# The rational stage of an attention, expert and MLP kernel: where the numerator is finished, and how PSUM is shared out

### What is the reference?

```
x = attention(q, k, v)           # 2 x 8 heads, 768 x 64, sinks and a window of 128
x = moe(x, ...)                  # 1536 rows of 512, 8 experts, top 1, with a skip
h = x @ w_in                     # 1536 x 512 @ 512 x 2048
P = a[0] + a[1]*h + a[2]*h*h + a[3]*h*h*h
Q = 1.0 + abs(b[0])*abs(h) + abs(b[1])*h*h
out = (P / (Q + 1e-6)) @ w_out   # 1536 x 2048 @ 2048 x 512
```

### What does the change do?

The `line` operation of ACT and its buffers go. DVE finishes the numerator itself with two fused operations: h = a1*h + g, written in place over h in its PSUM bank, and then g = (h + a0) * (1/den). A bank of h is so in use until the chunk's g is ready, and there are three of them; PE's inner(n+3) waits for `g_ready` of chunk n. In exchange there is one transpose bank; each transpose waits for the `x_lo` of the tile before it, and the schedule is wider: `turn(i)` = 1, 4, 7, 10 and `prepare(i)` = 3, 6, 9, 12. At the very start the four tiles use the three h banks and the transpose bank, so they wait for no one. DVE does `x_lo` behind its chunk's work. The rounds are written out in full on all engines. DVE waits for the coefficients once at its start.

```diff
@@ -1012,15 +1012,15 @@
     WARM_GATHER, WARM_SPLIT = 10, 2
     LAG_G = 1
     DEEP = 4
-    TURN = 4
+    HB = 3
 
     def turn(i):
 
-        return TURN + i % 2 + (LAG + 1) * (i // 2)
+        return 1 + 3 * i
 
     def prepare(i):
 
-        return turn(i) + LAG
+        return turn(i) + LAG - 1
 
     assert ROUNDS * MT == z.TT and ROUNDS >= 2 and MT == 4 and prepare(MT - 1) < C - LAG
     with ExitStack() as ctx:
@@ -1043,14 +1043,13 @@
         den_bias = sb("den_bias", [P, 1])
         side = [sb(f"side{i}", [P, NT]) for i in range(2)]
         square = [sb(f"square{i}", [P, NT]) for i in range(2)]
-        line = [sb(f"line{i}", [P, NT]) for i in range(2)]
         g = [sb(f"g{i}", [P, NT]) for i in range(DEEP)]
         den = [sb(f"den{i}", [P, NT]) for i in range(DEEP)]
         g_hi = [sb(f"g_hi{i}", [P, NT], F32R) for i in range(2)]
         g_lo = [sb(f"g_lo{i}", [P, NT], F32R) for i in range(2)]
 
-        h_ps = [ps(f"moe2_h_ps{i}", [P, NT]) for i in range(2)]
-        t_ps = [ps(f"x2T_ps{i}", [P, z.KD, P]) for i in range(2)]
+        h_ps = [ps(f"moe2_h_ps{i}", [P, NT]) for i in range(HB)]
+        t_ps = ps("x2T_ps", [P, z.KD, P])
         o_ps = [ps(f"o_ps{i}", [P, z.D]) for i in range(MT)]
 
         bias_ready = sem("bias_ready")
@@ -1090,16 +1088,20 @@
 
             return x2[:, i, :] if i < 2 else den[i][:]
 
-        def rounds(eng, body):
-
-            body(0, True, False)
-            with eng.Fori(1, ROUNDS - 1) as m:
-                body(m, False, False)
-            body(ROUNDS - 1, False, True)
+        def rounds(body):
+
+            for m in range(ROUNDS):
+                body(m, m == 0, m == ROUNDS - 1)
 
         def of_round(tensor, m):
 
-            return tensor[:, bass.ds(m % 2, 1)].rearrange("p o k t -> p (o k) t")
+            return tensor[:, m % 2]
+
+        def turned(m, i):
+
+            if m == 0 and i < HB:
+                return h_ps[i][:].rearrange("p (k t) -> p k t", k=z.KD)
+            return t_ps[:]
 
         def tiles_of(buffer):
 
@@ -1188,18 +1191,22 @@
                     rows = x2[:, i % 2, :]
                     pe.wait_ge(rows_gathered[i % 2], ((m - 1) * (MT // 2) + i // 2 + 1) * 16)
 
-                if i >= 2:
-                    pe.wait_ge(x_lo_ready, n - 1)
+                if m > 0:
+                    pe.wait_ge(x_lo_ready, n)
                 for k in range(z.KD):
-                    mm = pe.transpose(t_ps[i % 2][:, k, :], rows[:, k * P:(k + 1) * P], keep.ident[:])
+                    mm = pe.transpose(turned(m, i)[:, k, :], rows[:, k * P:(k + 1) * P], keep.ident[:])
                 mm.then_inc(x2T_done, 1)
 
-            def inner(m, c, free):
+            def inner(m, c):
+                bank = m * C + c
                 if c == 0:
                     pe.wait_ge(x_hi_ready, (m + 1) * MT)
-                if free:
-
-                    pe.wait_ge(line_ready, m * C + c - 1)
+                if bank < HB:
+
+                    pe.wait_ge(x_lo_ready, bank + 1)
+                else:
+
+                    pe.wait_ge(g_ready, bank - HB + 1)
                 f = slice(c * P, (c + 1) * P)
                 hi, lo = of_round(x_hi, m), of_round(x_lo, m)
                 parts = [(keep.w_in_hi, hi), (keep.w_in_lo, hi), (keep.w_in_hi, lo)]
@@ -1207,7 +1214,7 @@
                     if c == 0 and x is lo:
                         pe.wait_ge(x_lo_ready, (m + 1) * MT)
                     for k in range(z.KD):
-                        mm = pe.matmul(h_ps[c % 2][:], w[:, k, f], x[:, k, :], start=n == 0 and k == 0,
+                        mm = pe.matmul(h_ps[bank % HB][:], w[:, k, f], x[:, k, :], start=n == 0 and k == 0,
                                        stop=n == len(parts) - 1 and k == z.KD - 1)
                 mm.then_inc(h_done, 1)
 
@@ -1273,8 +1280,9 @@
                 if c >= 2 or not first:
 
                     act.wait_ge(num2_ready, n - 1)
-                act.activation(square[par][:], h_ps[par][:], ACT.Square).then_inc(square_ready, 1)
-                act.activation(side[par][:], h_ps[par][:], ACT.Abs, scale=b(0)).then_inc(side_ready, 1)
+                h = h_ps[n % HB][:]
+                act.activation(square[par][:], h, ACT.Square).then_inc(square_ready, 1)
+                act.activation(side[par][:], h, ACT.Abs, scale=b(0)).then_inc(side_ready, 1)
                 if c >= DEEP or not first:
 
                     act.wait_ge(g_lo_ready, n + 1 - DEEP)
@@ -1284,11 +1292,7 @@
 
                     for i in range(OB):
                         finish(m - 1, i)
-                act.activation(g[d][:], h_ps[par][:], ACT.Identity, bias=a(2), scale=a(3)).then_inc(num1_ready, 1)
-                if c >= 2 or not first:
-
-                    act.wait_ge(num_ready, n - 1)
-                act.activation(line[par][:], h_ps[par][:], ACT.Identity, bias=a(0), scale=a(1)).then_inc(line_ready, 1)
+                act.activation(g[d][:], h, ACT.Identity, bias=a(2), scale=a(3)).then_inc(num1_ready, 1)
                 if c == LAG - 1 and not first:
 
                     for i in range(OB, MT):
@@ -1354,21 +1358,22 @@
                     if first and c % 2 == 0:
                         dve.wait_ge(w_hi_ready, c + 1)
                         nc.vector.tensor_tensor(w_lo[:, c, :], w_raw[0][:], w_hi[:, c, :].bitcast(F32), ALU.subtract).then_inc(w_lo_ready[0], 1)
+                    h = h_ps[n % HB][:]
+                    dve.wait_ge(den_ready, n + 1)
+                    nc.vector.reciprocal(den[d][:], den[d][:]).then_inc(inv_ready, 1)
+                    dve.wait_ge(num2_ready, n + 1)
+                    nc.vector.scalar_tensor_tensor(out=h, in0=h, scalar=a(1), in1=g[d][:], op0=ALU.mult, op1=ALU.add).then_inc(num_ready, 1)
+                    dve.wait_ge(inv_ready, n + 1)
+                    dve.wait_ge(num_ready, n + 1)
+                    nc.vector.scalar_tensor_tensor(out=g[d][:], in0=h, scalar=a(0), in1=den[d][:], op0=ALU.add, op1=ALU.mult).then_inc(g_ready, 1)
                     for i in range(MT):
                         if not last and c == prepare(i):
                             low_x(m + 1, i)
-                    dve.wait_ge(den_ready, n + 1)
-                    nc.vector.reciprocal(den[d][:], den[d][:]).then_inc(inv_ready, 1)
-                    dve.wait_ge(num2_ready, n + 1)
-                    dve.wait_ge(line_ready, n + 1)
-                    nc.vector.tensor_tensor(g[d][:], g[d][:], line[c % 2][:], ALU.add).then_inc(num_ready, 1)
-                    dve.wait_ge(inv_ready, n + 1)
-                    dve.wait_ge(num_ready, n + 1)
-                    nc.vector.tensor_tensor(g[d][:], g[d][:], den[d][:], ALU.mult).then_inc(g_ready, 1)
-
+
+            dve.wait_ge(coef_loaded, 16)
             for i in range(MT):
                 low_x(0, i)
-            rounds(dve, body)
+            rounds(body)
 
 
 def program(nc, q, k, v, w_route, w1, w2, w_in, w_out, coef, out, n_sink, window):
...
```

More of the change, by code:

```diff
@@ L1075, in rational @@
         num2_ready = sem("num2_ready")
-        line_ready = sem("line_ready")
         num_ready = sem("num_ready")
@@ L1120, in _ @@
                 sp.dma_start(w_raw[c % 2][:], w_out[c * P:(c + 1) * P, :]).then_inc(raw_loaded[c % 2], 16)
-            with sp.Fori(0, ROUNDS) as m:
+            for m in range(ROUNDS):
                 for i in range(MT):
-                    sp.wait_ge(o_copied, m * MT + i + 1)
-                    sp.dma_start(out[bass.ds((m * MT + i) * P, P), :], o_sb[i % OB][:]).then_inc(o_stored[i % OB], 16)
+                    t = m * MT + i
+                    sp.wait_ge(o_copied, t + 1)
+                    sp.dma_start(out[t * P:(t + 1) * P, :], o_sb[i % OB][:]).then_inc(o_stored[i % OB], 16)
             for i, stored in enumerate(o_stored):
@@ L1130, in find @@
             def find(m):
-                pool.tensor_copy(place[:], keep.row[:, bass.ds(m * MT, MT)]).then_inc(placed, 1)
+                pool.tensor_copy(place[:], keep.row[:, m * MT:(m + 1) * MT]).then_inc(placed, 1)
                 pool.wait_ge(placed, m)
@@ L1176, in _ @@
                                         bounds_check=rows_dram.shape[0] - 1, oob_is_err=False).then_inc(first_gathered[i], 16)
-            rounds(pool, body)
+            rounds(body)
         @block.tensor
@@ L1242, in body @@
                     if c + LAG < C:
-                        inner(m, c + LAG, True)
+                        inner(m, c + LAG)
                     elif not last:
-                        inner(m + 1, c + LAG - C, True)
+                        inner(m + 1, c + LAG - C)
                     for i in range(MT):
@@ L1255, in _ @@
             for c in range(LAG):
-                inner(0, c, c >= 2)
-            rounds(pe, body)
+                inner(0, c)
+            rounds(body)
         @block.scalar
@@ L1263, in high_x @@
                 act.wait_ge(x2T_done, m * MT + i + 1)
-                act.activation(of_round(x_hi, m)[:, :, i * P:(i + 1) * P], t_ps[i % 2][:], ACT.Copy).then_inc(x_hi_ready, 1)
```

(5 more changed lines are left out.)

### Where does the old version spend its time?

How to read it: one execution, slowest core, us unless ns; L and a number is a source line. 1 busy time by engine, 2 the same in 40 slices (tenths; PEclk the granted TensorE clock), 3 DMA queues, 4 the chain that set the end, 5 groups by cost and what they waited for, 6 DMA issues and landing times. The chain is left out here.

```text
span 665.0 us, 9671 instructions
## 1 busy us (share of the span) xinstructions
PE 572.1 (86%) x3152; PEld 480.0 (72%) x3153; DVE 494.8 (74%) x471; ACT 335.1 (50%) x663; POOL 338.6 (51%) x245
## 2 busy tenths in 40 slices
PE   5678688798967999999687897989699999899985
PEld 5667577686957999999575675666588866688763
DVE  2698898974261426445239999899998999999994
ACT  2555546454601333345055575665756656755662
POOL 3453443400012664553126887668677666677763
PEclk9589989799977999999889999999899999999998
DMA  8773729800962859996122112100201000100001
GB/s 166 157 154 79 160 42 255 335 0 1 372 245 81 306 204 352 398 402 267 47 96 64 32 48 63 33 32 17 80 1 32 1 0 1 63 1 0 1 0 63
DMA packets 37782, 77.33 MB, mean 116 GB/s; under 512 B 3120, under 2 KB 14384, under 8 KB 37744
## 3 DMA queue, kind: packets, MB, share of 16 engines
q1 hardware_dynamic: 33616, 64.79, 31.5%
q0 software_dynamic: 2832, 9.70, 4.5%
q10 hardware_dynamic: 1296, 2.36, 0.9%
HBM read 63.21 MB, written 13.63 MB: 116 GB/s over the span
## 5 line engine op out<-in xcount | busy, mean ns | idle before, releaser
L1361 DVE RECIPROCAL den<-den 128x512 f32<-128x512 f32 x48 | 160.3, 3341 | 5.1 <-POOL den L1151 5.1
L1210 PE MATMUL moe_h_ps<-x_hi,work 128*128 128x512 f32 x384 | 101.4, 407 | 11.3 <-ACT line L1291 10.8
L1210 PEld LDWEIGHTS moe_h_ps<-x_hi,work 128*128 128x128 f32 x384 | 71.0, 190 | 37.4 <-ACT line L1291 20.2
L1229 PE MATMUL o_ps<-w_out_hi,g_hi 128*128 128x512 f32 x192 | 80.3, 418 | 19.8 <-ACT g_hi L1308 11.5
L1144 POOL TENSOR_TENSOR g_lo<-g,g_hi 128x512 fp32r<-128x512 f32 x48 | 62.0, 1291 | 63.2 <-ACT g_hi L1308 63.1
L1308 ACT ACTIVATE g_hi<-g 128x512 fp32r<-128x512 f32 x48 | 30.3, 632 | 117.2 <-DVE g L1367 117.2
L1151 POOL TENSOR_TENSOR den<-den,side 128x512 f32<-128x512 f32 x48 | 61.9, 1289 | 35.5 <-ACT den L1282 35.3
L1153 POOL TENSOR_TENSOR g<-g,square 128x512 f32<-128x512 f32 x48 | 77.9, 1623 | 1.0 <-ACT g L1287 0.8
L1230 PE MATMUL o_ps<-w_out_lo,g_hi 128*128 128x512 f32 x192 | 76.5, 398 | 0.0
L1367 DVE TENSOR_TENSOR g<-g,den 128x512 f32<-128x512 f32 x48 | 69.1, 1439 | 5.0
L863 PEld LDWEIGHTS h_ps<-xT,w_sb 128*128 128x128 f32 x576 | 67.6, 197 | 2.0 <-issue 1.4
(11 more groups left out here) (163 smaller groups left out, 1076.0 us busy)
## 6 DMA issues: line engine op xcount, KB each, us to landing
w_raw<-in_w SPq DMA_DIRECT2D x32, 512.0 KB, 6.6
w_sb<-in_w SPq DMA_DIRECT2D x8, 2048.0 KB, 11.2
k_raw<-in_k SPq DMA_DIRECT2D x16, 384.0 KB, 7.3
q_raw<-in_q SPq DMA_DIRECT2D x16, 384.0 KB, 10.1
rows_dram<-zero_rows SPq DMA_DIRECT2D x1, 4864.0 KB, 19.0
w_in_raw<-in_w_in POOLq DMA_DIRECT2D x8, 512.0 KB, 6.1
w_out_raw<-in_w_out SPq DMA_DIRECT2D x16, 256.0 KB, 2.6
v_sb<-in_v SPq DMA_DIRECT2D x4, 768.0 KB
```

What stands on the lines that cost most here:

```text
L1210: mm = pe.matmul(h_ps[c % 2][:], w[:, k, f], x[:, k, :], start=n == 0 and k == 0, stop=n == len(parts) - 1 and k == z.KD - 1)
L1229: pe.matmul(o_ps[i][:], g_hi[c % 2][:, tok(i)], w_hi[:, c, :], start=c == 0, stop=False)
L1361: nc.vector.reciprocal(den[d][:], den[d][:]).then_inc(inv_ready, 1)
```

### How long did it take before?

| what | value |
|---|---|
| median of three runs | 667.9 us |
| profiled execution, first to last instruction (span) | 665.0 us |
| time around the span: median less span | 2.9 us |
| busy share of the span: PE, DVE, ACT, POOL | 86%, 74%, 50%, 51% |
| DVE reciprocal (L1361), 48 times | 160.3 us |
| DVE add (L1364), 48 times | 64.6 us |
| DVE multiply (L1367), 48 times | 69.1 us |
| ACT `line` (L1291), 48 times | 37.7 us |
| mean granted TensorE clock | 0.951 of full speed |

### What was predicted before the run?

DVE bound the kernel, PE next: first g at 351.4, 45 PE pairs 250.9, last outers 8.4, transposes 2.8 make 613.5; end waits give 614.9, tail 619.3, 3 us allowance 622.3, 2.9 around the span 625.2 us; range 618 to 639.

### Did it help?

Change in run time: -5.5%.

The changed kernel takes 631.5 us in the median of four runs (630.4 to 632.0), the kernel before 667.8 beside it: ratio 0.9452, 95% interval 0.9435 to 0.9469. 625.2 was forecast, in a range of 618 to 639. The span fell from 665.0 to 629.8 us. The changed file's lines: 1217 inner; 1236, 1237, 1230 outer; 1363 reciprocal; 1365, 1368 the two fused operations; 1360 VectorE's w_out split; 1154, 1156, 1147 POOL's den, g, g_lo.

The account below looks back on a forecast made before the run.

Parts of the forecast that it names:

- DVE bound at 6.05, PE next at 5.575: Rational stage: DVE sets the pace at 6.05 us a chunk before the change; PE's inner and outer pair, 5.575, is next.
- The fused operations: DVE's two fused operations, one operand in PSUM: 0.72 us each, making DVE's chunk 4.74 us against 6.05.
- Three h banks with 5.7 us spare: Inner start to its g takes 11.0 us; PE returns to the bank after 16.7, so the wait costs nothing.
- The end: Last chunk: PE waits 0.5 us for g_hi and 0.84 for g_lo; the span ends 4.4 after PE's last matmul.
- the first round's allowance of 3 us: Added for what the count leaves out, mostly DVE's eight w_out splits, each waiting 0 to some 2.6 us for POOL.
- signs of being wrong: Fused operations over 1.15 us, gaps before the inner, or a low granted clock in the stage would disprove the forecast.
- The 2.9: Time in us around the span, added to the span of 622.3 to give the forecast 625.2.
- A transposed tile: Each transposed tile was taken to cost PE 0.35 us, 8 of them 2.8.
- Stalls come back at other places: Rival, chance 0.20: round ends cost 2.7 us twice as before (11 us), or w_out splits wait their full 2.6; 634 us.
- DVE stays the bound: Rival, chance 0.11: fused operations at 1.2 us each start to start give 640 us; at today's 1.26 and 1.52, 658.
- faster PE: Rival, chance 0.03: a steadier stream runs matmuls at 0.216 us in place of 0.232, giving 607 us.
- slower: Rival, chance 0.05: DVE's PSUM accesses queue behind POOL, two operations together over 3.22 us; 678 us at 3.43.

### Why was the prediction right, point by point?

- *DVE bound at 6.05, PE next at 5.575.* Shown from both sides: PE's pair is 5.56 to 5.59 after. Giving DVE work moved the time as this bound says, and taking work from PE did so in the second and third round, while in the first one POOL came next.
- *The fused operations.* 0.72 each was taken; 0.67 and 0.75 measured. DVE's work on a chunk was put at 4.74, and 4.70 shows where it runs freely. The write back to PSUM costs nothing more. The cause, that h is read from PSUM, is shown by the copy in SBUF.
- *Three h banks with 5.7 us spare.* From inner(47)'s start at 610.40 in the chain to the last g's end at 621.32 are 10.9 us, for 11.0. PE never waits for a bank after the stall at 370 us. With two banks it does.
- *The end.* PE's waits of 0.5 and 0.84 us were forecast; the brackets show 0.44 and 0.63, and 4.0 us lie between the last matmul and the end, for 4.4. By distances of starts, from the third last outer (615.84) to the end are 14.0 us, for 14.1 (8.37 + 1.34 + 4.4).
- *The mis-sized term: the first round's allowance of 3 us.* The mechanism, a split with two SBUF operands waiting for POOL, was named, and its single wait was bounded by 2.6 us, two POOL operations. It waited 7.4 (8.12 less 0.68), behind six. The bound's fault: it took two operations, and the earlier trace rows already had a wait of 3.7 us (4.32 less 0.62) behind three. POOL at that moment had no wait in its list, with den, g, g_lo and its own split behind each other. The spare 5.7 us of a bank took a part; PE lost 5.6, and then 2.7 in the pair at the low clock. 8.3 in place of 3 is 5.3 of the 6.3 us by which the median is above the forecast. So a gap before an inner and a low granted clock, both named as signs of being wrong, did show, in this one stretch; from 340 to 620 us there is no other low clock, and no other gap before an inner but that of inner(3), which was counted.
- *The rest.* The first reciprocal came 1.3 us later (347.89 for 346.57), as the stages ahead ended later. No stage ahead was changed, and this start differs from trace to trace, from 346.17 (PE without g_lo) to 350.48 us (one more operation on DVE). Against it, 1.7 us lie around the span, not 2.9: in every run with both numbers, before's too, the difference is 1.7. The 2.9 set the median of three runs against the span of one. That these two nearly cancel is luck. A transposed tile costs PE 0.45 us, not 0.35: in the chain after, a pair with a tile is 6.03 us (390.21 - 384.18) beside 5.57 (384.18 - 378.61), 0.8 us over eight tiles. Some 0.2 us are left unexplained.

```profile
378.61 2.79 PE moe_h_ps L1217 x12
...
384.18 2.80 PE moe_h_ps L1217 x12
...
390.21 2.80 PE moe_h_ps L1217 x12
```

- *The rivals.* "Stalls come back at other places" (634) came true in part, by its w_out half, though as one long wait and not as eight of 2.6 us; the round ends cost nothing. "DVE stays the bound" fits the SBUF copy, and "faster PE" nothing: 0.232 us a matmul held from 380 to 620 us at the full clock. Nothing was seen of "slower": the two fused operations took 1.4 us together, not 3.22.

### What carries over to other kernels?

An elementwise operation beside a busy GpSimd is priced by where its operands lie: finishing a product in the PSUM bank where it stands halved the cost of VectorE's two operations (2.78 us to 1.42), while the same fusing on SBUF, with the banks, gave 4 us. When such a move makes VectorE spare, look for the operations that still have two SBUF operands and ask what run of GpSimd work without a wait they can meet; that run, not one operation, is the bound of the wait. Moving such an operation to GpSimd is free only while another engine is slower: at PE's 5.575 us a chunk the splits cost nothing there, with DVE's 4.70 as the next bound they set the pace, 5.28 a chunk. A bank that is held longer needs more banks: compare start-to-release over the number of banks with the next bound, and where they are equal every delay goes through.

### What did the runs show of the hardware?

- A VectorE operation with two SBUF operands can fail to get its turn between GpSimd operations that follow each other: 8.12 us behind six, though by its row it had started 0.04 us before the first of them. The Trainium skill (SBUF — State Buffer, Who interferes with whom) says that "Issue order, not op shape, decides who blocks". This row does not agree: 0.04 us is too little to tell who was first at the beginning, but the other five GpSimd operations certainly came later, and the measurement decides.
- The same contention comes and goes with the moment: the fused operation on the SBUF copy took 0.65 us in one chunk and 1.16 in the next, and VectorE's other seven splits after the change 0.68 to 1.50 us.
- In PE's pause of 5.58 us the granted clock fell to the 1.2 GHz level (0.50 from 370 to 375.5 us), and the twelve matmuls after it took 5.3 us for 2.8 (0.44 us each for 0.23).
- An in-place write to PSUM was no dearer than a write to SBUF: 0.67 us for the fused operation that writes h in place, 0.75 for the one that writes g.
